# Second mixture of experts: scatters interleaved with weight work, output row numbers made on GpSimd, and the hidden columns split in two halves

**Profile.** How to read it: one execution, slowest core, us unless ns; L and a number is a source line. 1 busy time by engine, 2 the same in 40 slices (tenths; PEclk the granted TensorE clock), 3 DMA queues, 4 the chain that set the end, 5 groups by cost and what they waited for, 6 DMA issues and landing times.

```text
span 959.9 us, 16538 instructions
## 1 busy us (share of the span) xinstructions
PE 853.0 (89%) x4655; PEld 711.8 (74%) x4656; DVE 548.2 (57%) x910; ACT 368.7 (38%) x622; POOL 555.5 (58%) x360
## 2 busy tenths in 40 slices
PE   4899999999991899999999999998863959999994
PEld 4688888888881788788878787877642748888883
DVE  5888888888866344444434444443365354445541
ACT  3878787787863311212022202020432113443110
POOL 7675756666405988735246515138453747997371
PEclk8999999999995899999999999999976979999997
DMA  7635354343977676744335425246473735776331
GB/s 162 169 102 131 85 152 108 91 125 102 416 301 236 213 245 234 217 131 156 107 111 173 166 74 153 88 150 199 142 258 92 177 117 192 231 243 203 109 131 66
DMA packets 78209, 157.36 MB, mean 164 GB/s; under 512 B 27876, under 2 KB 28644, under 8 KB 75494
## 3 DMA queue, kind: packets, MB, share of 16 engines
q1 hardware_dynamic: 44742, 67.86, 23.4%
q10 hardware_dynamic: 26624, 67.12, 22.1%
q0 software_dynamic: 6816, 22.04, 6.8%
HBM read 107.66 MB, written 49.33 MB: 164 GB/s over the span
## 4 chain that ended last, share of the span: by engine, by line
PE 59%; issue 13%; POOL 12%; DMA 7%; DVE 5%; ACT 2%; SPq 1%; ACTq 0%; POOLq 0%; DVEq 0%
PE banks L1432 10%; PE banks L1434 10%; PE banks L1433 10%; POOL arena L789 9%; PE banks L1267 5%; PE banks L1285 4%; DMA tokens_and_shared<-rows_by_slot 4%; PE banks L1286 3%; PE banks L1258 3%; PE banks L1259 3%; PE banks L1235 3%; PE banks L1447 2%; PE banks L1297 2%; PE banks L1423 2%; POOL out_rows L855 1%
## 5 line engine op out<-in xcount | busy, mean ns | idle before, releaser
L789 POOL TENSOR_TENSOR arena<-raw_ring,arena 128x1024 fp32r<-128x1024 f32 x128 | 302.2, 2396 | 211.0 <-ACT arena L959 210.5
L959 ACT ACTIVATE arena<-raw_ring 128x1024 fp32r<-128x1024 f32 x128 | 133.4, 1058 | 448.7 <-PE banks L1434 259.1
L1432 PE MATMUL banks<-arena,split_h 128*128 x352 | 144.9, 412 | 14.9 <-DVE split_h L537 11.6
L1432 PE MATMUL banks<-arena,split_x 128*128 x352 | 142.9, 406 | 5.3 <-DVE split_x L504 5.3
L1434 PE MATMUL banks<-arena,split_h 128*128 x352 | 140.6, 399 | 0.0
L1433 PE MATMUL banks<-arena,split_h 128*128 x352 | 140.3, 399 | 0.0
L1434 PE MATMUL banks<-arena,split_x 128*128 x352 | 139.6, 397 | 0.0
L1433 PE MATMUL banks<-arena,split_x 128*128 x352 | 139.3, 396 | 0.0
L510 DVE TENSOR_SCALAR tokens_and_shared<-banks 128x512 f32<-128x512 f32 x88 | 60.7, 691 | 103.7 <-PE banks L1434 103.6
L1109 DVE TENSOR_TENSOR arena<-banks,arena 128x384 fp32r<-128x384 f32 x192 | 99.0, 543 | 20.6 <-ACT arena L887 20.6
L1103 DVE TENSOR_REDUCE top<-banks 128x1 f32<-128x768 f32 x96 | 91.1, 949 | 19.9 <-PE banks L1259 19.1
(11 more groups left out here) (201 smaller groups left out, 1384.3 us busy)
## 6 DMA issues: line engine op xcount, KB each, us to landing
raw_ring<-in_moe_w ACTq DMA_DIRECT2D x128, 512.0 KB, 4.0
tokens_and_shared<-rows_by_slot SPq DMA_DIRECT2D x37, 256.0 KB, 3.5
rows_by_slot<-arena SPq DMA_DIRECT2D x8, 1024.0 KB
raw_ring<-in_q SPq DMA_DIRECT2D x40, 192.0 KB, 3.6
raw_ring<-in_k SPq DMA_DIRECT2D x40, 192.0 KB, 4.0
results_by_slot<-tokens_and_shared SPq DMA_DIRECT2D x29, 256.0 KB, 3.4
rows_by_slot<-arena SPq DMA_DIRECT2D x5, 1028.0 KB
results_by_slot<-arena SPq DMA_DIRECT2D x5, 1024.0 KB
```

Of the source, the lines that this page charges most:

```text
L789: gp.tensor_tensor(arena[:, lo:lo + PIECE], ring[:, slot * PIECE:(slot + 1) * PIECE], arena[:, hi:hi + PIECE].bitcast(F32), ALU.subtract). ...
L959: act.activation(arena[:, hi:hi + PIECE], ring[:, slot * PIECE:(slot + 1) * PIECE], ACT.Copy).then_inc(w_high, 1)
L1432: pe.matmul(out_ap, left[:, 0, tile], hi, start=(b == 0), stop=False)
```

**Old kernel.**

| | us |
|---|---|
| time, median of 3 runs (lowest to highest) | 960.71 (956.44 to 960.71) |
| the profiled execution: its own time | 961.8 |
| its span | 959.9 |
| PE busy | 853.0 (89%) |
| POOL busy | 555.5 (58%) |
| DVE busy | 548.2 (57%) |
| ACT busy | 368.7 (38%) |
| low parts of the weights on POOL, line L789, 128 pieces | 302.2 |

**Reference program.**

```python
def reference(**kwargs):
    ...
    attn_out = _attn_ref(**attn_kwargs)
    x = np.ascontiguousarray(attn_out.transpose(0, 2, 1, 3)).reshape(B * S, H * D)
    x = _moe_ref(x=x, **moe_kwargs)      # for e, k: out[mask] += top2_w * (relu(x[mask] @ w1[e]) @ w2[e])
    return _moe2_ref(x=x, **moe2_kwargs)

def _moe2_ref(x, w_gate, w1, w2, capacity):
    ...
    expert_idx = np.argmax(logits, axis=1)
    gate_w = probs[np.arange(N), expert_idx]
    ...
    h = np.maximum(np.einsum('ecd,edf->ecf', disp, w1), 0.0)
    y = np.einsum('ecf,efd->ecd', h, w2)
    for i in range(N):
        if keep[i]:
            out[i] = gate_w[i] * y[expert_idx[i], pos[i]]
```

**Change tried.** In the first mixture the 8 low parts of the second expert no longer run all ahead of the 24 scatters: one low part goes before every three scatters. In the second mixture the gathers of the first choice's results alternate with the low parts of expert 0 (three gathers, one low part), and the 12 scatters alternate with the second half of expert 1's low parts; the three small gathers of row number and gate stand after the sixth scatter instead of ahead of the first. The output row number of each slot was made by VectorE, as a maximum with the number of an unused row; now GpSimd adds two integers just before it issues the output scatter, and what is stored by slot is the difference of the two row numbers. The 1024 hidden columns are handed from TensorE to VectorE and back in halves of 512, in both mixtures: `down` starts when the first half is split.

```diff
--- before.py
+++ after.py
@@ -160,7 +160,7 @@
         sums = sb("sums", [P, 2, QT])
         inv = sb("inv", [P, 2, QT])
         gates = sb("gates", [P, 2, NT])
-        empty_dest = sb("empty_dest", [P, SPARE])
+        empty_dest = sb("empty_dest", [P, SPARE], I32)
         meta = sb("meta", [P, TILES + E + 2], I32)
         slot_i = sb("slot_i", [P, 2, NT], I32)
         FIRST = TILES
@@ -252,6 +252,7 @@
         own_landed = [sem(f"own_landed_{t}") for t in range(FIRSTS[1])]
         sent = sem("sent")
         kept_free = sem("kept_free")
+        dest_ready = sem("dest_ready")
 
         class Stage:
 
@@ -458,7 +459,7 @@
                 link(dve.tensor_reduce(best, temp(1), AX, ALU.add))
                 link(dve.tensor_scalar(best, best, 1e-9, None, ALU.add))
                 link(dve.reciprocal(x_gate, best),
-                     dve.tensor_copy(x_dest, token[:, :]))
+                     dve.tensor_tensor(x_dest.bitcast(I32), token[:, :], moved, ALU.subtract))
                 dve.sem_inc(z.slots_ready, 1)
 
             dve.wait_ge(z.spread_summed, 1)
@@ -525,17 +526,17 @@
                     dve.wait_ge(own_landed[t], 16)
                 else:
                     dve.wait_ge(extra_landed, 16 * t + 16)
-                dve.tensor_tensor(dest[:, bass.ds(t, 1)], of_tile(extra[:, :, 0:1], t), empty_dest[:, bass.ds(t, 1)],
-                                  ALU.max).then_inc(z.y_copied, 1)
                 dve.tensor_scalar(of_tile(kept, t % KEPT), bank(1, DM), of_tile(extra[:, :, 1:2], t), None,
                                   ALU.mult).then_inc(z.y_copied, 1)
 
             def split_hidden(t):
-                dve.wait_ge(z.h_turned, t + 1)
-                dve.tensor_copy(split_h[:, 0, :], bank(4, F)).then_inc(z.h_split, 1)
-                dve.wait_ge(z.h_split, 2 * t + 1)
-                dve.tensor_tensor(split_h[:, 1, :], bank(4, F), split_h[:, 0, :].bitcast(F32),
-                                  ALU.subtract).then_inc(z.h_split, 1)
+                for half in range(2):
+                    cols = slice(half * 512, (half + 1) * 512)
+                    dve.wait_ge(z.h_turned, 2 * t + half + 1)
+                    dve.tensor_copy(split_h[:, 0, cols], bank(4 + half, 512)).then_inc(z.h_split, 1)
+                    dve.wait_ge(z.h_split, 4 * t + 2 * half + 3)
+                    dve.tensor_tensor(split_h[:, 1, cols], bank(4 + half, 512), split_h[:, 0, cols].bitcast(F32),
+                                      ALU.subtract).then_inc(z.h_split, 1)
 
             split_tile(0)
             relu(0)
@@ -808,9 +809,10 @@
                     gp.wait_ge(st[0].scattered, 16 * NT * 2)
                     gp.wait_ge(st[0].y_stored, 16 * sooner + 16)
                     gp.sem_inc(passed, 1)
-                    for t in range(NT):
-                        gather_results(gp, 0, t, x_tiles[:, t, :]).then_inc(gathered[t], 16)
-                    low_parts(1, 0, 0, PIECES // 2, PIECES)
+                    for p in range(PIECES // 2, PIECES):
+                        for t in range(3 * p - 3 * PIECES // 2, 3 * p - 3 * PIECES // 2 + 3):
+                            gather_results(gp, 0, t, x_tiles[:, t, :]).then_inc(gathered[t], 16)
+                        low_parts(1, 0, 0, p, p + 1)
                     low_parts(1, 1, 1, 0, PIECES // 2)
                     gp.wait_ge(st[0].all_stored, 1)
                     for t in range(NT):
@@ -824,22 +826,30 @@
                     gp.indirect_dma_start(out=x_first[:, t, :], out_offset=None, in_=token_rows[s][:, :],
                                           in_offset=bass.IndirectOffsetOnAxis(pick_i[:, t:t + 1], 0)
                                           ).then_inc(z.first_landed[t], 16)
-                if s == 1:
-                    low_parts(1, 1, 1, PIECES // 2, PIECES)
-                    gp.wait_ge(own_stored, 16)
-                    for t in range(FIRSTS[s]):
-                        gp.indirect_dma_start(out=extra[:, t, :], out_offset=None, in_=own_rows[:, :],
-                                              in_offset=bass.IndirectOffsetOnAxis(pick_i[:, t:t + 1], 0)
-                                              ).then_inc(own_landed[t], 16)
+                def scatter(t, c):
+                    gp.indirect_dma_start(out=rows[s][:, :],
+                                          out_offset=bass.IndirectOffsetOnAxis(slot_i[:, c, t:t + 1], 0),
+                                          in_=x_wide[:, t, 0:DM + s * 2], in_offset=None).then_inc(z.scattered, 16)
+
                 if s == 0:
-                    low_parts(s, 0, 0, PIECES // 2, PIECES)
-                    low_parts(s, 1, 1)
-                gp.wait_ge(z.slots_ready, 1)
-                for t in range(NT):
-                    for c in range(2 - s):
-                        gp.indirect_dma_start(out=rows[s][:, :],
-                                              out_offset=bass.IndirectOffsetOnAxis(slot_i[:, c, t:t + 1], 0),
-                                              in_=x_wide[:, t, 0:DM + s * 2], in_offset=None).then_inc(z.scattered, 16)
+                    low_parts(0, 0, 0, PIECES // 2, PIECES)
+                    gp.wait_ge(z.slots_ready, 1)
+                    for p in range(PIECES):
+                        low_parts(0, 1, 1, p, p + 1)
+                        for n in range(3 * p, 3 * p + 3):
+                            scatter(n // 2, n % 2)
+                else:
+                    gp.wait_ge(z.slots_ready, 1)
+                    for p in range(4):
+                        if p == 2:
+                            gp.wait_ge(own_stored, 16)
+                            for t in range(FIRSTS[s]):
+                                gp.indirect_dma_start(out=extra[:, t, :], out_offset=None, in_=own_rows[:, :],
+                                                      in_offset=bass.IndirectOffsetOnAxis(pick_i[:, t:t + 1], 0)
+                                                      ).then_inc(own_landed[t], 16)
+                        for t in range(3 * p, 3 * p + 3):
+                            scatter(t, 0)
+                        low_parts(1, 1, 1, PIECES // 2 + p, PIECES // 2 + p + 1)
                 with gp.Fori(1, 4) as i:
                     low_parts(s, 2 * i, 0)
                     low_parts(s, 2 * i + 1, 1)
@@ -851,7 +861,10 @@
                     if t >= KEPT:
                         gp.wait_ge(sent, 16 * (t - KEPT + 1))
                         gp.sem_inc(kept_free, 1)
-                    gp.wait_ge(st[1].y_copied, 2 * t + 2)
+                    gp.wait_ge(st[1].y_copied, t + 1)
+                    gp.sem_inc(passed, 1)
+                    gp.tensor_tensor(dest[:, t:t + 1], extra[:, t, 0:1].bitcast(I32), empty_dest[:, t:t + 1], ALU.add).then_inc(dest_ready, 1)
+                    gp.wait_ge(dest_ready, t + 1)
                     gp.indirect_dma_start(out=out[:, :], out_offset=bass.IndirectOffsetOnAxis(dest[:, t:t + 1], 0),
                                           in_=kept[:, t % KEPT, :], in_offset=None).then_inc(sent, 16)
 
@@ -1345,6 +1358,7 @@
                 z = st[s]
                 pe.sem_inc(z.h_done, 1)
                 pe.sem_inc(z.y_done, 1)
+                pe.sem_inc(z.h_split, 2)
                 pe.wait_ge(small_landed, 48)
                 if s == 0:
                     pe.wait_ge(share_added, HEADS)
@@ -1423,9 +1437,11 @@
                         mm = pe.transpose(bank(0, DM)[:, b * P:(b + 1) * P], src[:, b * P:(b + 1) * P], ident[:, :])
                     mm.then_inc(z.tile_turned, 1)
 
-                def product(out_ap, left, blocks, weights_at, stride):
+                def product(out_ap, left, blocks, weights_at, stride, ready=None):
 
                     for b in range(blocks):
+                        if ready is not None and b % 4 == 0:
+                            ready(b // 4)
                         hi = arena[:, bass.ds(weights_at + b * stride, 512)]
                         lo = arena[:, bass.ds(weights_at + DB * F + b * stride, 512)]
                         tile = slice(b * P, (b + 1) * P)
@@ -1445,12 +1461,14 @@
                         pe.wait_ge(z.relu_done, 2 * t + half + 1)
                         for b in range(4 * half, 4 * half + 4):
                             mm = pe.transpose(bank(4, F)[:, b * P:(b + 1) * P], h_tile[:, b * P:(b + 1) * P], ident[:, :])
-                    mm.then_inc(z.h_turned, 1)
+                        mm.then_inc(z.h_turned, 1)
 
                 def down(t, e):
-                    pe.wait_ge(z.h_split, 2 * t + 2)
+                    def hidden(half):
+                        pe.wait_ge(z.h_split, 4 * t + 2 * half + 4)
+
                     pe.wait_ge(w_low, PIECES * (E * s + e) + PIECES)
-                    product(bank(1, DM), split_h, FB, (e % 2) * BLOCK + 2 * DB * F, DM).then_inc(z.y_done, 1)
+                    product(bank(1, DM), split_h, FB, (e % 2) * BLOCK + 2 * DB * F, DM, hidden).then_inc(z.y_done, 1)
 
                 turn_tile(0)
                 up(0, expert(0))
```

**Predicted.** TensorE was taken to set the pace where the change acts, except early in the second mixture, where it waited on the scatters. Terms -8.5 - 1.5 - 2.8 + 1.3 = -11.5 us gave 949 us, 80% range 942 to 955.5.

**After the run.** Run time went down by 1.5%.

| | before | after |
|---|---|---|
| time, median of 10 runs (lowest to highest), us | 960.09 (955.79 to 963.93) | 944.81 (942.5 to 946.5) |
| ratio, 95% interval | | 0.9846 (0.9826 to 0.9866) |
| span of the profiled execution, us | 959.9 | 939.5 |

The account below looks back on a forecast made before the run.

Parts of the forecast that it names:

- a VectorE operation that GpSimd shuts out: Second mixture's first copy into the output rows: the 6.65 us row-number operation leaves VectorE; 8.5 us together with earlier scatters.
- no other VectorE work nearby shows the lockout: Around the second mixture's first copy: only the 128x1 row-number operation, 6.65 us against 0.16 us for the next, is shut out.
- The scatters' earlier end: Second mixture on GpSimd: scatters start during the row-number and gate store, fill 2.34 us idle, end 0.5 to 4.5 us sooner.
- the first waiting `down`: Early second mixture on TensorE: start moves from 781.94 us to near 771.5 to 775.3, 6.6 to 10.4 us less.
- one low part left behind the last scatter: Second mixture on GpSimd: the new order leaves one low part after the last scatter; scatters end 0.5 to 4.5 us sooner.
- Less slow clock behind that wait: Early second mixture: less TensorE idling shortens the slow-clock matmuls behind it, 0.79 us each, by about 1.5 us.
- The halves: Last tile of each mixture: half of two 1.21 us split operations leaves TensorE's wait, about 1.4 us twice.
- The costs: First mixture: expert 1's low parts up to 26 us later, about 1 us; tail: GpSimd's addition, some 0.3 us.
- The strongest way to a slower kernel: Scattering beside the store delays both, late low parts starve TensorE in both mixtures, clock falling: about 966 us; slower: chance 0.03.

**Why the prediction was right, and where its sum was short.**

The prediction was 949 us (942 to 955.5), 11.5 us faster; measured were 944.81 us, 15.3 us faster. Its sum was 8.5 us for a VectorE operation that GpSimd shuts out and for earlier scatters, 1.5 us for less slow clock behind them, 2.8 us for the halves, less 1.3 us of costs.

**The main cause is a VectorE operation on a single column that was shut out by GpSimd.** Before the change, the 128x1 operation that makes the output row numbers took 6.65 us at the second mixture's first copy and ended within 0.02 us of the last of four low parts of weights on GpSimd; everything behind it on VectorE, and TensorE's next `down` product, waited. With that operation alone moved to GpSimd the kernel took 948.82 us against 957.62 (ratio 0.9888, 0.9838 to 0.9938), and the second copy came 44.8 instead of 51.3 us after the first turn. Left on VectorE, with one of its two operands read from PSUM, it took 0.16 us beside the same low parts and the kernel 949.47 us (ratio 0.9887). So what counts is that both operands lay in SBUF. The Trainium skill says so too ("SBUF — State Buffer", section "SBUF: two separate sides"): a VectorE instruction with two SBUF inputs and a GpSimd instruction that reads SBUF need the same pair of ports, and whichever comes second waits. Both runs agree with that rule. The Trainium skill's page has the ports held for one instruction. The five shorter delays of later tiles, 0.49 to 2.26 us, agree, since each ended with the low part under way. The first instance does not: it started in the second of four low parts of some 2.3 us each and came through only after the fourth, and in the changed kernel with the operation put back it started in the second of five and ended with the fifth, after 8.30 us. Why the first instance waits for the whole row and the later ones don't stays open.

Taken alone, the operation is the largest part of the gain, 8.8 of 15.3 us. In the changed kernel it is worth less: with the operation put back on VectorE that kernel took 947.27 us (ratio 0.9891, 0.9854 to 0.9928, against 0.9846), a loss of some 4 us that is not resolved from noise. The prediction's remark that no other VectorE work nearby shows the lockout holds only for the start of the second mixture.

**The scatters' earlier end** was forecast as 0.5 to 4.5 us, with the first waiting `down` 6.6 to 10.4 us sooner altogether. The last scatter came 25.0 us after the first turn instead of 29.5, the upper end, because the small gathers no longer waited 2.34 us for their store and one low part of 2.3 us moved behind the last scatter; that `down` came 9.2 us sooner, counted from the first turn. Put back to the old order, the changed kernel lost 3.9 us up to the second copy (45.0 for 41.1 us) and its ratio was 0.9896 (0.986 to 0.9932) against 0.9846 (0.9826 to 0.9866), which is likely a loss of some 4 us but not resolved. A detail of this step was incomplete: the prediction spoke of one low part left behind the last scatter. With the four of the next expert, which came there before as well, five follow in a row, and with the row numbers back on VectorE the operation took 8.30 us there. Without the move, the early scatters would have led into a longer lockout: the first copy came 38.1 us after the first turn, against 39.7 before and 28.8 in the changed kernel. The two parts belong together.

**Less slow clock behind that wait**, forecast as 1.5 us: from this `down` to the second copy the changed kernel needs 7.17 us at a granted clock of 0.79, the kernel before 8.17 us at 0.70, so 1.0 us less.

**The halves are the term that was mis-sized.** Forecast were 1.4 us at the last tile of each mixture, 2.8 us. The wait itself was as forecast: 2.83 us became 1.49 in the first mixture and 3.14 became 1.79 in the second. What was left out is TensorE's clock after the wait. In the kernel before, the 24 matmuls behind the longer waits ran at a granted clock of 0.77 and 0.65 and kept TensorE busy for 7.2 and 8.6 us, that is partly at the lower level of 1.2 GHz; in the kernel with halves alone they had 1.00, 2.4 GHz, and took 5.7 and 5.8 us. It doesn't happen in every execution: without halves three of six such steps were slow (11.0, 11.1 and 12.8 us, the others 9.4 to 9.9), with halves one of ten (10.3; the others 8.1 to 8.7). So few cases don't show that the halves prevent the fall, and equally long waits were followed by either clock.

With the halves alone the kernel took 951.3 us against 957.62 (ratio 0.9929, 0.9892 to 0.9966), 6.3 us. The two steps of its traced execution are 7.0 us shorter than in that of the kernel before (11.0 + 12.8 - 8.1 - 8.7), but there both steps of the kernel before were slow; averaged over all traces the steps are 4.3 us shorter with halves, of which the waits are some 2.5. The clock is also seen in the times: executions of the kernel before at a mean granted clock of 0.957 to 0.959 took 952 to 954 us, those at 0.947 and 0.948 took 959 to 965, and the halves alone at 0.957 to 0.959 took 947 to 952 us. At that clock the halves are thus worth about the forecast 2.8 us (means of three and five executions: 952.7 and 949.8 us); what goes beyond it comes with a higher mean clock. As an estimate from these figures, this term was worth 4.3 to 6.3 us, and it accounts for 1.5 to 3.5 of the 3.8 us by which the sum was short.

**The costs**, forecast as 1.3 us, were smaller: the traces show about 0.3 us of them. GpSimd's addition takes 0.18 us, and from the end of the last copy to the start of the last scatter it is 0.88 us instead of 0.28; VectorE's operation of 0.3 us ahead of the copy is gone. The reordering in the first mixture was expected to cost about 1 us. The trace has 1.6 us in one step of that size (13.9 for 12.3 us at the fourth step, for a wait on a tile's load), but no difference over the whole mixture: between its first and last copies lie 351.2 to 352.8 us in three kernels with the reordering and halves, 349.3 and 353.1 in two without it, one with halves alone and one with the row numbers as well.

**The strongest way to a slower kernel**, scatters delayed by the store beside them and late low parts starving TensorE at 966 us, did not occur in the changed kernel: the small gathers started with 0.16 us of idle time, and the one wait of TensorE that the trace lays to a low part was 0.9 us.

Whether the terms simply add is not resolved. Row numbers and halves together gave 0.9873 (0.9835 to 0.9911), less gain than 0.9888 x 0.9929 = 0.9818 would be, though the intervals of the factors cover it. Of the 6.5 us that the traces differ ahead of the second mixture, the last step explains 2.9; the first turn came between 732.3 and 740.5 us in all eight traces, also where nothing ahead of it was changed (735.5 and 740.5), with TensorE waiting 2.9 to 7.6 us in all for loads of tiles. The rest is taken as spread between executions; with one trace of each kernel that is likely, not shown.

**What to carry to other kernels.**

Look in VectorE's timeline for an operation whose duration is out of proportion to its size, and lay GpSimd's timeline beside it: if it ends with GpSimd's work, read one operand from PSUM or move the operation. A short wait of TensorE ahead of the last product of a stage costs more than its length where the clock falls behind it, so price it with the product's time at either clock. And reorder a queue only after asking what will follow the last item that somebody waits for.

**What the runs showed of the hardware that was not expected.**

- A VectorE operation with both operands in SBUF can be kept out by several GpSimd instructions in immediate sequence, not only by the one under way: 6.65 and 6.87 us, ending with the last of four low parts, and 8.30 us, ending with the last of five. In five later cases of the kernel before it got through after the one under way (at most 2.26 us). With one operand in PSUM it took 0.16 us.
- Ahead of the last `down` products, waits of 2.8 to 3.2 us were followed by a fallen clock in three of six traced cases, and waits of 1.5 to 2.1 us in one of ten. The same program's times spread over 12 us (951.94 to 964.65), largely in step with its mean granted clock.
